# An expert's first weights split early, part of it on GpSimd, and the first tile's product in three f32r passes

**Profiler page.** The page is one execution under the profiler, slowest core; times in us unless marked ns, Lnnn a source line. Parts: engine busy times, 40 slices in busy tenths (PEclk is TensorE's granted clock), DMA queues, the critical chain, the costliest instruction groups (busy, mean ns, idle before and its releaser), DMA issues.

```text
span 411.0 us, 8076 instructions
## 1 busy us (share of the span) xinstructions
PE 398.7 (97%) x2713; PEld 320.0 (78%) x2714; DVE 266.4 (65%) x454; ACT 220.0 (54%) x461; POOL 92.2 (22%) x132
## 2 busy tenths in 40 slices
PE   6899998999999999999999999999999999999996
PEld 2677777467888888888888878888887788888885
DVE  4799898789745436272216497787777877656262
ACT  1688997723737337374318585365545763434150
POOL 1697870121112001111030003810104212000110
PEclk9999999999999999999999999999999999999999
DMA  8996453443989941619140006521105213130042
GB/s 285 413 347 223 159 178 104 132 177 97 378 277 395 370 196 54 226 51 328 55 128 26 2 1 231 153 53 26 26 0 104 69 37 50 51 53 26 26 129 102
DMA packets 36286, 58.95 MB, mean 143 GB/s; under 512 B 20000, under 2 KB 20384, under 8 KB 36000
## 3 DMA queue, kind: packets, MB, share of 16 engines
q1 hardware_dynamic: 32384, 48.59, 35.7%
q0 software_dynamic: 2000, 6.56, 5.5%
q10 hardware_dynamic: 1872, 3.41, 2.2%
HBM read 40.46 MB, written 13.63 MB: 132 GB/s over the span
## 4 chain that ended last, share of the span: by engine, by line
PE 82%; DVE 7%; DMA 4%; ACT 3%; issue 3%; DVEq 1%; POOL 0%; SPq 0%; ACTq 0%; POOLq 0%
PE ps L1678 15%; PE ps L1680 15%; PE ps L1679 15%; PE ps L1825 8%; PE ps L1827 8%; PE ps L1826 8%; PE ps L1702 2%; DMA xin<-xd,slot_list 2%; PE ps L1537 2%; PE ps L1508 2%; DMA kfull<-k_full 2%; PE ps L1518 2%; PE ps L1673 1%; PE ps L1725 1%; DVE s L1024 1%
## 5 line engine op out<-in xcount | busy, mean ns | idle before, releaser
L1825 PE MATMUL ps<-z_h,mix_h 128*128 128x512 f32 x144 | 56.2, 390 | 0.0
L1827 PE MATMUL ps<-z_h,mix_l 128*128 128x512 f32 x144 | 56.0, 389 | 0.0
L1826 PE MATMUL ps<-z_l,mix_h 128*128 128x512 f32 x144 | 56.0, 389 | 0.0
L785 ACT ACTIVATE p<-s,nmax 128x120 f32<-128x120 f32 x96 | 36.5, 385 | 12.8 <-DVE nmax L1030 12.8
L1678 PE MATMUL ps<-w_h,hT_h 128*128 128x512 f32 x104 | 42.0, 404 | 0.4 <-DVE w_l L1163 0.3
L1163 DVE TENSOR_TENSOR w_l<-w_raw,w_h (+1 forms) x32 | 37.5, 1217 | 7.0 <-ACT w_h L836 7.0
L1680 PE MATMUL ps<-w_l,hT_h 128*128 128x512 f32 x104 | 40.7, 391 | 0.0
L1679 PE MATMUL ps<-w_h,hT_l 128*128 128x512 f32 x104 | 40.5, 390 | 0.0
L1678 PE MATMUL ps<-w_h,xT_h 128*128 128x512 f32 x96 | 38.5, 401 | 0.0
L1680 PE MATMUL ps<-w_l,xT_h 128*128 128x512 f32 x96 | 37.5, 390 | 0.0
L1679 PE MATMUL ps<-w_h,xT_l 128*128 128x512 f32 x96 | 37.4, 390 | 0.0
(11 more groups left out here) (276 smaller groups left out, 896.5 us busy)
## 6 DMA issues: line engine op xcount, KB each, us to landing
w_raw<-w SPq DMA_DIRECT2D x32, 512.0 KB, 5.6
mix_raw<-mix SPq DMA_DIRECT2D x6, 768.0 KB, 5.8
kfull<-k_full SPq DMA_DIRECT2D x8, 400.0 KB, 6.6
q_all<-q_t SPq DMA_DIRECT2D x6, 512.0 KB, 7.5
vpad<-v_pad SPq DMA_DIRECT2D x4, 768.0 KB, 8.6
xd<-x_sb SPq DMA_DIRECT2D x12, 256.0 KB, 2.7
ys<-y_sb ACTq DMA_DIRECT2D x12, 256.0 KB, 2.0
out<-o SPq DMA_DIRECT2D x11, 256.0 KB, 2.0
```

The lines of the kernel that those rows point to most:

```text
L785: e = act.activation(p_sb[s][:, n // PAIRS, n % PAIRS, :], s_sb[s][:, n, :], ACT.Exp, bias=nmax[s][:, n:n + 1], accum_out=rsum[s][:, n, 0:1])
L1825: pe.matmul(ps[:, i, :], w_h, zh, start=(jb == 0 and m == 0), stop=False)
L1826: pe.matmul(ps[:, i, :], w_h, zl, start=False, stop=False)
L1827: mm = pe.matmul(ps[:, i, :], w_l, zh, start=False, stop=(jb == TPB - 1 and m == 1))
```

**Starting point.**

| what | value |
|---|---|
| median of 3 executions | 412.75 us (412.52 to 413.55) |
| the profiled execution | 413.06 us, span 411.0 us |
| busy: TensorE, VectorE, ScalarE, GpSimd | 97%, 65%, 54%, 22% |
| first gather of slots issued by GpSimd | 71.14 us |
| first f32 pass of tile 0's first product | 76.47 us |
| fourth split of w1 on VectorE | 89.39 us, 1.21 us long |
| copy of the slot list on VectorE | 90.52 us |
| granted clock of TensorE, 50 to 130 us | 1.00 of full speed |

**Computes.**

```python
# attention: window of 16 keys to each side, and one summary (max of keys, mean of values) for each 32
a = softmax(concat([scores_l_m, scores_s], axis=-1))
x = a @ concat([v, v_sum], axis=2)
# experts: D = 512, F = 1024, E = 8, 2 x 768 tokens
fresh_e = argmax(x[b, s] @ w_gate)
e = fresh_e if s == 0 or local_gate[b, s] < 0.5 else prev_e
h = maximum(x[b, s] @ w1[e], 0.0)
out[b, s] = p[e] * (h @ w2[e])
# mixing: theta = x @ w_theta; two products over the tokens with x cos(theta), x sin(theta)
u = x + yr + yi
return u + maximum(u @ w_ch, 0.0)
```

**Patch.** Tile 0's first product takes the split slots and split weights, in three f32r matmuls for each block, and no raw copy of the slots is kept. The high parts of w1 are written earlier on ScalarE, the first of them ahead of the last attention tile; the low parts 0, 1 and 3 are written by GpSimd, part 2 by VectorE. VectorE's queue passes their end on, ahead of the routing's first scan. The turn of the routing's values stands ahead of the product; three other insertions on TensorE move to later blocks. The keys of the second batch share one semaphore.

```diff
--- before.py
+++ after.py
@@ -224,7 +224,6 @@
         xT_l = sb("xT_l", [P, KD, P], f32r)
         plane1 = nc.alloc_sbuf_tensor_at("plane1", [P, 2 * KD, P], u16, offset=at[0] + DM * 4)
         h_sb = sb("h_sb", [P, F])
-        xT_f = nc.alloc_sbuf_tensor_at("xT_f", [P, KD, P], f32, offset=at[0])
         y_sb = sb("y_sb", [P, DM])
         y_last = h_sb[:, 0:DM]
         half_sb, plane_sb = (half0, half1), (plane0, plane1)
@@ -318,7 +317,8 @@
         ys_t = ys.rearrange("(t p) n -> t p n", p=P)
 
         const_in, rconst_in, wg_in = sem("const_in"), sem("rconst_in"), sem("wg_in")
-        kfull_in = [[sem(f"kfull_in{b}{a}") for a in range(PAIRS)] for b in range(B)]
+        kfull_in = [sem(f"kfull_in0{a}") for a in range(PAIRS)]
+        kfull_next = sem("kfull_next")
         q_in = [sem(f"q_in{n}") for n in range(3)]
         v_in = [[sem(f"v_in{b}{i}") for i in range(2)] for b in range(B)]
         v_top, v_low, v_set = sem("v_top"), sem("v_low"), sem("v_set")
@@ -352,7 +352,7 @@
         lanes_ready, list_ready, list_done = sem("lanes_ready"), sem("list_ready"), sem("list_done")
         now_set = sem("now_set")
         w1_hi, w2_hi = sem("w1_hi"), sem("w2_hi")
-        w1_split, w2_split = sem("w1_split"), sem("w2_split")
+        w1_split, w2_split, first_split = sem("w1_split"), sem("w2_split"), sem("first_split")
         xTf_h, hT_hi = sem("xTf_h"), sem("hT_hi")
         wth_in, wth_hi, wth_split = sem("wth_in"), sem("wth_hi"), sem("wth_split")
         w1_in = [sem(f"w1_in{i}") for i in range(STEPS)]
@@ -498,12 +498,12 @@
 
             def load_keys(b):
                 for a in range(PAIRS):
-                    sp.dma_start(kfull_sb[b][:, a, :], kfull_d[b, :, a, :]).then_inc(kfull_in[b][a], 16)
+                    sp.dma_start(kfull_sb[b][:, a, :], kfull_d[b, :, a, :]).then_inc(kfull_next if b else kfull_in[a], 16)
 
             load_keys(0)
             load_q(0)
             sp.dma_start(const[:, 0:C_UT], const_d[:, 0:C_UT]).then_inc(const_in, 16)
-            sp.wait_ge(kfull_in[0][1], 16)
+            sp.wait_ge(kfull_in[1], 16)
             load_v(0)
             sp.dma_start(wg[:, :, :], wg_d).then_inc(wg_in, 16)
             load_q(1)
@@ -618,9 +618,11 @@
                 b, s, at = g // TPB, g % 2, g % TPB * P
                 if g >= 2:
                     pool.wait_ge(scores_ready, g - 1)
-                if g in (0, TPB):
+                if g == 0:
                     for a in range(PAIRS):
-                        pool.wait_ge(kfull_in[b][a], 16)
+                        pool.wait_ge(kfull_in[a], 16)
+                if g == TPB:
+                    pool.wait_ge(kfull_next, PAIRS * 16)
                 for u in range(2):
                     c = pool.tensor_copy(kw_sb[s][:, :, u, 0:WK], kfull_sb[b][:, :, at + u * SUB:at + u * SUB + WK])
                 if not summaries:
@@ -677,6 +679,12 @@
                 pool.indirect_dma_start(out=xin[:, :], out_offset=None, in_=xd[0:S, :],
                                         in_offset=bass.IndirectOffsetOnAxis(ap=slot_list[:, t:t + 1], axis=0)).then_inc(xin_in, 16)
 
+            def first_rest(i):
+
+                part = slice(i * SW, (i + 1) * SW)
+                pool.wait_ge(w1_hi, i + 1)
+                pool.tensor_tensor(w1_l[:, part, :], w1_raw[:, part, :], w1_h[:, part, :].bitcast(f32), ALU.subtract).then_inc(first_split, 1)
+
             key_window(2)
             value_window(0)
             key_window(3)
@@ -685,9 +693,13 @@
             move_rows(0, 1)
             for g in range(NT):
                 if g == NT - 1:
+                    first_rest(0)
                     pool.wait_ge(x0_saved, 16 * TPB)
                     pool.wait_ge(olist_done, 1)
                     load_first(0)
+                    first_rest(1)
+                    pool.wait_ge(av_ready, NT - VB + 1)
+                    first_rest(3)
                 if g == TPB:
                     pool.wait_ge(rconst_in, 16)
                     pool.tensor_copy(tri_b[:, :], const[:, C_UT:C_UT + P]).then_inc(matrices_ready, 1)
@@ -816,8 +828,15 @@
             exps(1, 1, range(0, H // 2), first=True)
             pT_copy(0, 0)
             exps(1, 1, range(H // 2, H), first=True)
+            def first_round(i):
+                act.wait_ge(w1_in[i], 16)
+                act.activation(w1_h[:, i * SW:(i + 1) * SW, :], w1_raw[:, i * SW:(i + 1) * SW, :], ACT.Copy).then_inc(w1_hi, 1)
+
             for g in range(1, NT):
                 tile(g, g % 2, ex=g + 1 < NT)
+                if g == NT - 2:
+                    act.wait_ge(scores_ready, NT)
+                    first_round(0)
             def unit(n):
                 act.activation(mix_h[:, bass.ds(n, 1), :], mix_raw[:, bass.ds(n, 1), :], ACT.Copy).then_inc(unit_h, 1)
 
@@ -858,15 +877,11 @@
                 act.wait_ge(y_taken, t + 1)
                 act.dma_start(ys_t[bass.ds(t, 1)], y).then_inc(y_stored, 16)
 
-            act.wait_ge(scores_ready, NT)
-            for i in range(STEPS):
-                if i == STEPS // 2:
-                    xaT_copy(NT - 1)
-                    act.sem_inc(xTf_h, 1)
-                act.wait_ge(w1_in[i], 16)
-                act.activation(w1_h[:, i * SW:(i + 1) * SW, :], w1_raw[:, i * SW:(i + 1) * SW, :], ACT.Copy).then_inc(w1_hi, 1)
-            act.wait_ge(xTf_ready, 1)
-            act.activation(xT_f[:, :, :], ps[:, B_XTF, :].rearrange("p (a k) -> p a k", k=P), ACT.Copy).then_inc(xTf_taken, 1)
+            first_round(1)
+            first_round(2)
+            xaT_copy(NT - 1)
+            first_round(3)
+            xT_copy(0, xT_h=hT_h[:, 0:KD, :])
             act.wait_ge(av_ready, NT)
             for i in range(STEPS):
                 act.wait_ge(w2_in[i], 16)
@@ -1008,7 +1023,10 @@
 
             def key_summary(b, pairs):
                 for a in pairs:
-                    dve.wait_ge(kfull_in[b][a], 16)
+                    if b:
+                        dve.wait_ge(kfull_next, PAIRS * 16)
+                    else:
+                        dve.wait_ge(kfull_in[a], 16)
                     dve.tensor_reduce(out=kmax[:, b * PAIRS + a, :],
                                       in_=kfull_sb[b][:, a, WINDOW:WINDOW + S].rearrange("p (n k) -> p n k", k=BLOCK),
                                       op=ALU.max, axis=AX).then_inc(kmax_done, 1)
@@ -1184,7 +1202,7 @@
                 tile(g, g % 2)
                 key_summary(1, {1: [0, 1], 2: [2, 3]}.get(g, []))
             lg_copy(NT - 2)
-            w1_step(0)
+            w1_step(2)
             lg_copy(NT - 1)
 
             def unit(n):
@@ -1239,10 +1257,11 @@
             link(dve.tensor_tensor(r_eq[:, :, :], r_eq[:, :, :], const[:, C_KEY:C_IOTA].rearrange("p (j e) -> p j e", e=E), ALU.mult))
             link(dve.tensor_reduce(out=r_i[:, :], in_=r_eq[:, :, :], op=ALU.min, axis=AX))
             dve.scalar_tensor_tensor(r_v[:, :], r_i[:, :], BIG, r_f[:, :], ALU.add, ALU.mult).then_inc(v_ready, 1)
-            w1_step(1)
+            xT_copy(0, xT_h=hT_h[:, 0:KD, :], xT_l=hT_l[:, 0:KD, :])
+            dve.wait_ge(first_split, STEPS - 1)
+            dve.sem_inc(w1_split, STEPS - 1)
             dve.wait_ge(vT_ready, 1)
             dve.tensor_tensor_scan(r_scan[:, :], ps[0:NT, B_R, 0:P], zero[0:NT, 0:P], 0.0, ALU.max, ALU.max).then_inc(scan_ready, 1)
-            w1_step(2)
             dve.wait_ge(back_ready, 1)
             link(dve.tensor_tensor_scan(r_carry[:, 1:NT + 1], ps[:, B_R, R_ENDS:R_ENDS + NT], zero[:, 0:NT], 0.0, ALU.max, ALU.max))
             link(dve.tensor_tensor(r_w[:, :], ps[:, B_R, R_BACK:R_BACK + NT], r_carry[:, 0:NT], ALU.max))
@@ -1289,7 +1308,6 @@
                 dve.tensor_tensor(r_ol[:, part, :], r_lane[:, part].unsqueeze(2).broadcast_to([P, NT // 2, P]),
                                   const[:, C_LANE:C_OWN].unsqueeze(1).broadcast_to([P, NT // 2, P]), ALU.is_equal).then_inc(lanes_ready, 1)
 
-            w1_step(3)
             dve.wait_ge(list_ready, 1)
             dve.tensor_copy(slot_list[:, FIRST_TILES:NS], ps[:, B_R, R_LIST + FIRST_TILES:R_LIST + NS]).then_inc(list_done, 1)
             hT_copy(0, [0])
@@ -1679,11 +1697,11 @@
                 pe.matmul(ps[:, bank, :], a_l[:, k, :], w_h[:, n, :], start=False, stop=False)
                 return pe.matmul(ps[:, bank, :], a_h[:, k, :], w_l[:, n, :], start=False, stop=(k == last))
 
-            def product1(t, place, middle=None):
+            def product1(t, place, middle=None, at=KD // 2):
                 pe.wait_ge(xTf_taken, t + 1)
                 pe.wait_ge(h_taken, t)
                 for k in range(KD):
-                    if middle and k == KD // 2:
+                    if middle and k == at:
                         middle()
                     pe.wait_ge(w1_split, place * STEPS + (STEPS + k + 1))
                     for c in range(SW):
@@ -1717,17 +1735,15 @@
 
             transpose_slots(0, first=True)
             keep_warm(WARM_SLOTS)
-            for i in range(STEPS):
```

(13 more changed lines are left out.)

**Estimate beforehand.** It took TensorE (97% busy) as the bound, with gains only from what is taken out between 75 and 99 us; 412.75 less 0.3 us gave a forecast of 412.4 us, range 411.2 to 414.4.

**After the run.** The edit cost 1.4% of the run time.

| | before | after |
|---|---|---|
| median | 412.81 us (4 runs) | 418.62 us (417.84 to 419.3, 4 runs) |
| ratio after to before | | 1.0137, 95% interval 1.0115 to 1.0159 |
| span of the profiled execution | 411.0 us | 416.0 us |
| mean granted clock of TensorE | 1.00 | 0.988 |

The change made the kernel slower by 5.8 us. The page of the kernel after has the place in one line: the clock of TensorE by slices of 10.4 us, in tenths.

The account below looks back on a forecast made before the run.

Parts of the forecast that it names:

- how long GpSimd takes: Low parts of w1 on GpSimd: 1024 elements with two inputs take an estimated 2.3 us, from 0.61 us per 512-element copy.
- strongest way to a loss: GpSimd's subtract at 252 elements per 1.25 us, near 5 us each; product and routing start at about 82 us; 415.5 us.
- who waits for whom: GpSimd's last two low parts end at about 77 us undisturbed, near 78 if VectorE's two-input passes get in their way.
- the sum: Whole kernel: 412.75 us less 0.3 us, with TensorE ending tile 0's second product 0 to 0.7 us earlier.
- Three passes in place of f32: Tile 0's first product: 24 f32r matmuls, about 5.5 us, for sixteen f32 passes, about 7.5 us: 1.9 us less.
- the product to start 0.9 to 1.8 us later: Tile 0's first product, at 76.47 us before, now also needs the slots' low part and all four of w1.
- The new wait for the splits of w2: Third of w2's four splits ends at 94.6 to 95.7 us; TensorE, amid tile 0's second product, comes at 94.4.

**Why the prediction was wrong.**

It forecast 412.4 us, in a range of 411.2 to 414.4, with a chance of 0.50 for a change of less than 0.3%; the kernel took 418.62 us against 412.81.

**The main cause** is that GpSimd's subtractions, which write the low parts of the weights (the raw weights less their rounded high parts), hold up VectorE on the path to the first gather, and that TensorE, left without work, then runs at half its clock. VectorE's conversion of a few slot numbers (places in the order by expert), normally 0.17 us, began 0.02 us after GpSimd's first subtraction and took 2.37 us; TensorE paused for 2.15 us, and its clock was 0.50 of 2.4 GHz from 73 to 83 us. The shown share: the kernel before with one such subtraction added, and nothing else of the change, took 416.96 us against 412.48, which is 4.5 of the 5.8 us (2.7 to 5.7 by the interval of that comparison). The rest was not isolated. Two holds later in the path (VectorE's subtraction, 2.89 us in place of 1.22, and a multiplication of 21 numbers, 1.34 in place of 0.16) are in it.

**Right: how long GpSimd takes.** The prediction put a subtraction of 1024 elements at 2.3 us; they took 2.35, 2.36 and 2.60 us. Its strongest way to a loss was that GpSimd needs near 5 us each, so that tile 0's first product starts at about 82 us and the kernel takes 415.5 us. The product did start at 82.57 us, but not for that reason, and the kernel took 3.1 us more than that. The Trainium skill, GPSIMD Engine Reference, section 3.1, gives 4497 ns for 2048 elements; half of that is 2.25 us as an estimate, and the trace agrees, with 2.35 us for the first.

**Wrong: who waits for whom.** The prediction let VectorE's two-input passes get in GpSimd's way and cost at most 1 us there. GpSimd lost little: its third subtraction, begun while VectorE's was still under way, took 2.60 us instead of 2.35. It is VectorE that was held, by up to 7.0 us in one instruction: with part 0 of the low parts moved behind the gather, its subtraction took 8.20 us instead of 1.22, to beyond the end of all three of GpSimd's, and the kernel took 419.87 us. This is the step that failed. It was weighed only for the product's start, not for the small routing steps that share VectorE's queue. With fills with zeros in place of GpSimd's subtractions (the low parts left out), VectorE's subtraction took 1.22 us beside a fill of 0.96 us, and 1.23 us beside three fills in a row. A fill reads nothing, so it is GpSimd's reading that holds VectorE's subtraction. The small steps were held by fills too: three conversions took 0.94, 0.98 and 0.91 us in place of 0.17, and the multiplication of 21 numbers 0.95 us in place of 0.16.

The Trainium skill, SBUF — State Buffer, section "Who interferes with whom", says the same of the shared ports: an instruction of VectorE with two inputs from SBUF is in conflict with GpSimd's reads and not with its writes, and one in a mode that uses both port pairs is in conflict with GpSimd. The traces agree with the first, with 8.20 us beside subtractions and 1.22 us beside a fill. The small conversion, 2.37 us beside a subtraction and 0.94 us beside a fill, fits the second, but no run here shows in which mode it ran. It also says that whoever issues first has the pair for its whole instruction. By their records VectorE's subtraction started 0.16 us ahead of GpSimd's, and yet ended 1.1 us behind the last of three; here the measurement decides, and an earlier start did not protect it.

**Missing: the clock.** The prediction priced each delay at its length, and put nothing for a slower clock. In the kernel before with the one subtraction added, VectorE's instruction was 1.56 us longer and TensorE paused for 1.51 us, but the kernel lost 4.5 us, because the stretch from the last weighting to the first product took 9.84 us, nearly all of it at clock 0.50, instead of 6.50 at 1.00. That kernel also shows it from one execution to the next: two with a mean clock of 0.988 took 417.64 and 418.43 us, two with 0.996 took 415.95 and 416.29 us. With two fills in place of each of GpSimd's subtractions, the profiled execution had a pause of 1.46 us and the clock stayed at 1.00. Seven of that kernel's ten executions kept the clock at 1.00, with a median of 413.09 us; three had a mean of 0.996 (where in them it fell was not traced) and took 414.53 to 415.34 us. The median of all ten was 413.18 us, a loss of 0.6. So nearly equal pauses can end with either clock, and the clock makes most of the difference in price.

**Near, where GpSimd is kept short: the sum.** Three passes in place of f32 were to save 1.9 us, the product to start 0.9 to 1.8 us later, tile 1's product to start at 85.5 to 86.4 us, and the kernel to end 0.3 us earlier. These terms do not add up: 86.02 us, plus 0.9 to 1.8, less 1.9, is 85.0 to 85.9. With one short fill in place of each subtraction, behind the gather, the product started at 77.11 us (before 76.47), 0.6 later. From there to tile 1's product, at 85.26, it was 8.15 us instead of 9.55, a saving of 1.4. The kernel took 412.26 us against 412.55, ratio 0.9997 (0.9979 to 1.0015): a gain of 0.3 us is neither shown nor excluded. The low parts were nearly free in that kernel, so it says nothing of their price. The new wait for the splits of w2, the second weights, was there too: 0.60 us at the start of tile 0's second product, where the prediction had put it in the middle.

**Not seen: VectorE alone is too late as well.** With all four low parts on VectorE and none on GpSimd, nothing was held, but TensorE waited for 3.71 us, the clock fell before the product, and the kernel took 417.78 us against 412.55. The f32 product of the kernel before needed none of the low parts and started at 76.47 us with no long pause ahead of it; here the three passes, which saved 1.4 us, did not pay for the wait.

**What to carry to other kernels.**

An idle GpSimd is no free place for elementwise work: look at what VectorE does in the same microseconds, small conversions above all, and ask what waits for those. Price a pause of TensorE at its length and at the half clock that may follow it, here 4.5 us for a hold of 1.6. A slower form of product that can start at once, and keeps TensorE busy while operands are made, may beat a shorter one that must wait for them.

**What the runs showed of the hardware that was not expected.**

- Successive subtractions on GpSimd left no gap that VectorE got into: its one subtraction took 8.20 us beside three of them, and 6.11 us beside two. By the records it had started 0.16 and 0.36 us ahead of them.
- A conversion of 128x5 numbers on VectorE was held by GpSimd's subtraction (2.37 us) and by its fill (0.94 us), in place of 0.17. Its copies from PSUM ran at 0.29 us with GpSimd's subtraction under way.
- A pause of 1.51 us was followed by the lower clock, one of 1.46 us in another kernel was not. In the ten us ahead of them TensorE had been busy for 8.8 and 9.5 us. What decides it was not tried, and the second kernel had a lower mean clock, 0.996, in three of its ten executions.
- Once down, the clock stayed at 0.50 for 7 to 10 us in the five profiled executions in which it fell, with TensorE at work in most of that time.
